# Windowed attention by half query tiles, and the rounding of half of w_in on another engine

**Profile.** The page is one execution under the profiler, slowest core; times in us unless marked ns, Lnnn a source line. Parts: engine busy times, 40 slices in busy tenths (PEclk is TensorE's granted clock), DMA queues, the critical chain, the costliest instruction groups (busy, mean ns, idle before and its releaser), DMA issues.

```text
span 696.6 us, 12379 instructions
## 1 busy us (share of the span) xinstructions
PE 687.4 (99%) x3496; PEld 560.1 (80%) x3497; DVE 367.1 (53%) x831; ACT 214.4 (31%) x503; POOL 443.8 (64%) x280
## 2 busy tenths in 40 slices
PE   7999999999999999999999999999999999999997
PEld 5777788888888888888887888888888888888885
DVE  6788532222353224542476665656556566565654
ACT  7899442222332223222341211211112111121111
POOL 8899879500003100039869889979994999976372
PEclk9999999999999999999999999999999999999999
DMA  8565485000112101145283698597877887867677
GB/s 240 176 207 218 159 305 208 1 0 1 24 26 82 52 0 22 26 151 194 85 333 111 202 309 279 176 315 223 264 267 243 269 280 265 269 194 220 200 245 259
DMA packets 89602, 123.61 MB, mean 177 GB/s; under 512 B 26848, under 2 KB 55648, under 8 KB 89056
## 3 DMA queue, kind: packets, MB, share of 16 engines
q1 hardware_dynamic: 47616, 65.77, 29.6%
q10 hardware_dynamic: 38112, 44.84, 19.2%
q0 software_dynamic: 3840, 12.59, 5.6%
HBM read 81.74 MB, written 39.32 MB: 174 GB/s over the span
## 4 chain that ended last, share of the span: by engine, by line
PE 93%; ACT 3%; DVE 2%; DMA 0%; issue 0%; SPq 0%; DVEq 0%; ACTq 0%
PE bank L1861 24%; PE bank L1816 23%; PE bank L1677 19%; PE bank L1729 19%; PE bank L1632 3%; ACT arena L896 2%; PE bank L1594 2%; PE bank L1623 2%; PE bank L1828 1%; DVE arena L1164 1%; DMA arena<-in_k 0%; DVE arena L1186 0%; PE bank L1744 0%; PE bank L1839 0%; ACT arena L909 0%
## 5 line engine op out<-in xcount | busy, mean ns | idle before, releaser
L753 POOL TENSOR_TENSOR ring<-ring_raw,ring 128x2048 fp32r<-128x2048 f32 x32 | 147.7, 4617 | 2.5
L1861 PE MATMUL bank<-ring,hidT_hi 128*128 (+1 forms) x448 | 138.3, 390 | 0.0
L813 POOL DMA_INDIRECT sorted_x<-y_rows,arena x24 | 23.5, 979 | 173.4 <-issue 93.3
L751 POOL TENSOR_TENSOR ring<-ring_raw,ones 128x2048 fp32r<-128x2048 f32 x32 | 115.3, 3603 | 22.6 <-DMA ring_raw<-in_moe_w 22.6
L1816 PE MATMUL bank<-ring,xsT_hi 128*128 x464 | 124.5, 390 | 0.2 <-DVE xsT_lo L1371 0.2
L1729 PE MATMUL bank<-gated_hi,w_out_sb 128*128 128x512 f32 x384 | 118.4, 390 | 0.0
L1816 PEld LDWEIGHTS bank<-ring,xsT_hi 128*128 128x128 f32 x464 | 86.9, 188 | 18.9 <-issue 1.1
L1861 PEld LDWEIGHTS bank<-ring,hidT_hi 128*128 128x128 f32 x448 | 83.9, 188 | 17.4
L1237 DVE TENSOR_TENSOR bank<-bank,arena 128x512 f32<-128x512 f32 x48 | 33.4, 696 | 103.8 <-ACT arena L963 103.5
L1861 PE MATMUL bank<-ring,hidT_lo 128*128 (+1 forms) x224 | 87.2, 389 | 0.0
L1729 PEld LDWEIGHTS bank<-gated_hi,w_out_sb 128*128 128x128 f32 x384 | 71.9, 188 | 14.9
(11 more groups left out here) (226 smaller groups left out, 994.4 us busy)
## 6 DMA issues: line engine op xcount, KB each, us to landing
ring_raw<-in_moe_w SPq DMA_DIRECT2D x48, 512.0 KB, 5.6
hid_by_lane<-hid ACTq DMA_DIRECT2D x28, 512.0 KB, 4.1
hid_lanes<-hid_by_lane ACTq DMA_DIRECT2D x28, 512.0 KB, 4.5
ring_raw<-in_moe_w SPq DMA_DIRECT2D x8, 1024.0 KB, 6.4
sorted_y<-ys ACTq DMA_DIRECT2D x30, 256.0 KB, 3.9
xs<-sorted_x ACTq DMA_DIRECT2D x100, 64.0 KB, 3.4
sorted_y<-zeros SPq DMA_DIRECT2D x1, 4864.0 KB, 25.8
arena<-in_k SPq DMA_DIRECT2D x7, 520.0 KB, 6.2
```

The lines of the kernel that those rows point to most:

```text
L751: pool.tensor_tensor(hi, raw, one_like(raw), ALU.mult).then_inc(rounded, 1)
L753: ins = pool.tensor_tensor(lo, raw, hi.bitcast(F32), ALU.subtract)
L813: pool.indirect_dma_start(out=sorted_x[:, :], out_offset=bass.IndirectOffsetOnAxis(ap=row_at[k][:, kk:kk + 1], axis=0), in_=y_rows_all[:, ...
L1861: last = pe.matmul(bank[into][:, :], x[:, c * P:(c + 1) * P], ring[:, bass.ds(at * 2 * WE + (w + CH * FE + c * DM), DM)], start=c == 0 and ...
```

**Starting point.**

| | before |
|---|---|
| median of the timed runs | 699.33 us (698.46 to 699.74) |
| the profiled execution's own time | 698.35 us |
| its span | 696.6 us |
| TensorE busy | 687.4 us (99%) |
| GpSimd, VectorE, ScalarE busy | 443.8, 367.1, 214.4 us |
| granted TensorE clock, mean | 0.999 |

**Task.**

```python
# q, k, v: (2, 8, 768, 64); n_sink 4, window 128
scores = scale * np.matmul(q, k.transpose(0, 1, 3, 2))
rel = pos[:, None] - pos[None, :]
keep = (pos < n_sink) | ((rel >= 0) & (rel < window))
scores = np.where(keep, scores, -1e9)
a = np.exp(scores - np.max(scores, axis=-1, keepdims=True))
a = a / (np.sum(a, axis=-1, keepdims=True) + 1e-09)
x = np.matmul(a, v)                      # then reshaped to (1536, 512)
...
h = x @ w_in                             # w_in: (512, 2048)
x = (h - np.tanh(h)) @ w_out             # w_out: (2048, 512)
...
# per token: the best 2 of 8 experts by noisy logits, out += weight * (relu(x @ w1[e]) @ w2[e])
```

**Change tried.** Each query tile of 128 is handled as two halves of 64 queries. A half sees two half tiles of keys ("wide", 128 keys that lie before it or with it) and, in a second product, one more half tile and the four sinks (68 keys): 196 columns in place of 260. Keys are laid out in memory as twelve half tiles, each followed by the sinks. The folding of the two triangles is gone: the 128 wide columns and the 68 others are transposed separately, ScalarE copies the wide ones, VectorE the others without a mask, and each is multiplied with its own rows of the values (`v_rows`, `v_half`). GpSimd no longer adds halves or scales sinks apart. GpSimd rounds the first half of w_in (eight pieces), which ScalarE did. The masks are built anew, the loads of keys, values and w_in are reordered, and two warm-up matmuls of seven are dropped.

```diff
-WARM = 7
+WARM = 5
...
-    SEG = 3 * P + 2 * n_sink
-    KEYS = WIN + 2 * SEG
-    SC = WIN + 2 * n_sink
+    HALVES = 2 * QT
+    HKEYS = D + n_sink
+    SEEN = P + HKEYS
+    SC = -(-SEEN // 16) * 16
...
             def split_w_in(j):
                 piece = slice(j * WIDE, (j + 1) * WIDE)
 
-                pool.wait_ge(w_in_rounded, j + 1)
+                if j < PAIRS:
+                    pool.wait_ge(w_in_loaded[j // 2], 16)
+                    pool.tensor_tensor(w_in_hi[:, piece], w_in_flat[:, piece], one_like(w_in_flat[:, piece]),
+                                       ALU.mult).then_inc(w_in_first_rounded, 1)
+                    pool.wait_ge(w_in_first_rounded, j + 1)
+                else:
+                    pool.wait_ge(w_in_rounded, j - PAIRS + 1)
                 pool.tensor_tensor(w_in_lo[:, piece], w_in_flat[:, piece], w_in_hi[:, piece].bitcast(F32),
                                    ALU.subtract).then_inc(w_in_split, 1)
...
-                lo, hi = max(2, 3 * half), 3 * half + 3
-
-                pool.wait_ge(exp_done, 2 * QT * p + QT * (half + 1))
-                own = probs[b][:, lo:hi, :, W0 + P:W0 + WIN].rearrange("p i u c -> p (i u) c")
-                back = probs[b][:, lo:hi, :, W0:W0 + P].rearrange("p i u c -> p (i u) c")
-                pool.tensor_tensor(own, own, back, ALU.add).then_inc(combined, 1)
+                lo, hi = max(1, 3 * half), 3 * half + 3
                 pool.wait_ge(inv_ready, 2 * p + half + 1)
...
+                rows = probs[b][:, lo:hi, :, 0:SEEN].rearrange("p i u c -> p (i u) c")
+                pool.tensor_tensor(rows, rows, row_inv[b][:, 2 * lo:2 * hi, None].to_broadcast([P, 2 * (hi - lo), SEEN]),
                                    ALU.mult).then_inc(probs_ready, 1)
-                for i in range(lo, hi):
-                    at = 0 if i % 2 == 0 else W0 + WIN
-                    last = pool.tensor_tensor(sink_probs[b][:, :, i - 2, 0:n_sink], probs[b][:, i, :, at:at + n_sink],
-                                              row_inv[b][:, 2 * i:2 * i + 2, None].to_broadcast([P, 2, n_sink]), ALU.mult)
-                last.then_inc(sinks_ready, 1)
...
             def probs_out(p, g):
 
                 act.wait_ge(turned, 6 * p + 2 * g + 1)
-                if g < 2:
-                    act.copy(probsT[g][:, 0:3, :].rearrange("p a q -> p (a q)"),
-                             turn_bank[0][:, 0:3 * P]).then_inc(probs_act, 1)
-                else:
-                    act.copy(probsT_both[:, :, 2 * QT - 1, :],
-                             turn_bank[0][:, 0:2 * P].rearrange("p (u q) -> p u q", u=2)).then_inc(probs_act, 1)
+                act.copy(wideT[:, :, g * WIN:(g + 1) * WIN],
+                         turn_bank[0][:, :].rearrange("p (u c) -> p u c", u=2)).then_inc(probs_act, 1)
...
-                for j in range(W_IN_FROM[p], W_IN_FROM[p + 1]):
-                    round_w_in(j)
...
             def probs_out(p, g):
 
-                if p == 0 and g == 0:
-                    dve.wait_ge(turn_masks_ready, 2)
                 dve.wait_ge(turned, 6 * p + 2 * g + 2)
-                n = 2 if g == 0 else 3
-                home = probsT_both[:, :, 3:5, :] if g == 0 else (
-                    probsT[g - 1][:, 5:11, :].rearrange("p (i l) q -> p i l q", l=2))
-                both_parts = turn_bank[1][:, 0:n * P].rearrange("p (i q) -> p i q", q=P)
-                dve.tensor_tensor(home, both_parts[:, :, None, :].to_broadcast([P, n, 2, P]),
-                                  turn_mask[:, None, :, :].to_broadcast([P, n, 2, P]), ALU.mult).then_inc(probs_dve, 1)
+                lo, hi = max(1, 2 * g), 2 * g + 2
+                dve.tensor_copy(halfT[0:HKEYS, :, (lo - 1) * P:(hi - 1) * P],
+                                turn_bank[1][0:HKEYS, 0:2 * (hi - lo) * P].rearrange("p (u c) -> p u c", u=2)
+                                ).then_inc(probs_dve, 1)
...
-                at, w = cols(i)
-                for u in range(2):
-                    if at_tile >= 2:
-
-                        pe.wait_ge(scores_masked, 2 * (at_tile - 2) + u + 1)
-                    rows = slice(D * u, D * u + D)
-                    pe.matmul(score_bank[2 * (i % 2) + u][:, at:at + w], qT[b][rows, i * P:(i + 1) * P],
-                              kT[b][rows, keys(i):keys(i) + w], start=True, stop=True).then_inc(scores_ready, 1)
+                for wide in (True, False):
+                    for half in range(2):
+                        for u in range(2):
+                            if at_tile >= 2 and wide and half == 0:
+
+                                pe.wait_ge(scores_masked, 2 * (at_tile - 2) + u + 1)
+                            rows, queries = slice(D * u, D * u + D), slice(D * half, D * half + D)
+                            lhs = qT[b][rows, i * P + D * half:i * P + D * half + D]
+                            home = score_bank[2 * (i % 2) + u]
+                            if wide:
+                                t = 0 if i == 0 else i - 1 + half
+                                last = pe.matmul(home[queries, 0:P].rearrange("q (h k) -> q h k", h=2), lhs,
+                                                 kT[b][rows, 2 * t:2 * t + 2, 0:D], start=True, stop=True,
+                                                 skip_group_check=True)
+                            elif i > 0:
+                                last = pe.matmul(home[queries, P:SEEN], lhs, kT[b][rows, 2 * i - half, :],
+                                                 start=True, stop=True, skip_group_check=True)
+                            if half == 1 and wide == (i == 0):
+                                last.then_inc(scores_ready, 1)
...
-                for to, out_of, blocks in ((0, probs_act, plain), (1, probs_dve, masked)):
+                for to, out_of in ((0, probs_act), (1, probs_dve)):
...
+                    tiles = range(max(to, 2 * g), 2 * g + 2)
+                    for j, i in enumerate(tiles):
...
+                        for u in range(2):
+                            at = (u * len(tiles) + j) * P
+                            if to == 0:
+                                last = pe.transpose(turn_bank[0][:, at:at + P], probs[b][:, i, u, 0:P], ident[:, :])
+                            else:
+                                last = pe.transpose(turn_bank[1][0:HKEYS, at:at + P], probs[b][:, i, u, P:SEEN], ident[:, :])
                     last.then_inc(turned, 1)
...
+            def values(p, half, v_of, rows, src, turned_rows_of, q_from, q_to, shift, start=False):
+
+                at = half * HALF_S
                 for u in range(2):
...
+                    last = pe.matmul(attn_bank[half][D * u:D * u + D, q_from - at:q_to - at],
+                                     v_of[p % 2][0:rows, src, D * u:D * u + D],
+                                     turned_rows_of[0:rows, u, q_from - shift:q_to - shift],
+                                     start=start, stop=False, skip_group_check=True)
                 return last
...
+            def attend(p, half):
+
+                at, end = half * HALF_S, (half + 1) * HALF_S
+                for i in range(QT):
+                    q_from = max(at, 0 if i == 0 else i * P + D)
+                    q_to = min(end, (i + 1) * P + D)
+                    if q_from < q_to:
+                        values(p, half, v_rows, P, i, wideT, q_from, q_to, 0, start=q_from == at)
+                for i in range(max(1, 3 * half), 3 * half + 3):
+                    for h in range(2):
+                        last = values(p, half, v_half, HKEYS, 2 * i - h - 1, halfT, i * P + h * D, i * P + h * D + D, P)
+                last.then_inc(attn_ready, 1)
```

More of the change, by code:

```diff
@@ L74, in build @@
     SK = 32
-    SEG = 3 * P + 2 * n_sink
-    KEYS = WIN + 2 * SEG
-    SC = WIN + 2 * n_sink
-    W0 = n_sink
+    HALVES = 2 * QT
+    HKEYS = D + n_sink
+    SEEN = P + HKEYS
+    SC = -(-SEEN // 16) * 16
+    assert window == P and n_sink <= D
     assert 2 * D == P and H // 2 == CH and QT == 6 and KB == CH and KB * SK == P and 2 * E <= SK and TOK % BLK == 0 and n_sink <= SK and window <= P
@@ L115, in build @@
         zeros = sb("zeros", [P, DM])
-        mask_far = sb("mask_far", [P, SC])
-        mask_one = sb("mask_one", [P, WIN])
+        mask_far = sb("mask_far", [P, SEEN])
+        mask_one = sb("mask_one", [P, SEEN])
         mask_zero = sb("mask_zero", [P, P])
-        turn_mask = sb("turn_mask", [P, 2, P])
         exp_warm = sb("exp_warm", [P, 1])
@@ L154, in build @@
         WIDE = WE // (2 * PAIRS)
+        W_IN_PAIRS = (2, 4, 5, 6)
         W_IN_FROM = (0, 0, 0, 1, 2, 3, 4, 6, 8)
@@ L180, in build @@
         qT = [part([S]) for b in range(2)]
-        kT = [part([KEYS]) for b in range(2)]
+        kT = [part([HALVES, HKEYS]) for b in range(2)]
+        used[0] = max(used[0], W_OUT_GROUPS[2][1] * 2 * DM - 2 * QT * 2 * SC)
         qk_end = used[0]
@@ L186, in build @@
         assert W_OUT_GROUPS[1][1] * 2 * DM <= qk_end + QT * 2 * SC
```

(175 more changed lines are left out.)

5 lines of the change are left out of this document (removed).

**Forecast.** TensorE was taken as the chain through the attention and after: +4 to +8 us over seven pairs, less 2 to 4 us back where ScalarE leads, net about +3 us, giving 702.5 us, from 692 to 711.

**Effect.** The kernel needs nearly the same time, 0.42% more.

| | before | after |
|---|---|---|
| median of 15 runs each | 698.26 us (697.35 to 700.48) | 700.52 us (696.69 to 705.87) |
| ratio, with its 95% interval | | 1.0042 (1.0026 to 1.0058) |
| profiled execution, its span | 698.35, 696.6 us | 703.68, 701.9 us |
| mean granted clock in the runs after | | 0.989 to 0.999 |

The change made the kernel 0.42% slower. The profiled execution lies above the median, so its losses are larger than the usual ones. The runs after are spread over 9 us and mostly follow the clock: the fastest, 696.69 us, had 0.999; the two slowest, 705.41 and 705.87 us, had 0.989 and 0.992.

What follows compares the result with a forecast made beforehand.

Steps and rivals of the forecast that it cites:

- the score products: Attention on TensorE: a group of two query tiles takes 1.40 us, three groups cost 0.9 us more per pair.
- the transposes: Attention on TensorE: transposes go from 16 to 22, costing 0.66 us more per pair.
- the products with the values: Attention on TensorE: columns fall from 1,920 to 1,408 a head, saving 0.95 us a pair if paid by columns alone.
- The two-at-a-time reading: Score products on TensorE: only two instructions overlap, as eight of 260 columns took 1.08 us, not 1.79 us singly.
- four quarters at once: Rival for score products: all four overlap, group about 0.7 us, kernel near 692 us; chance of faster 0.35.
- the attention's gain or loss reaches the end: After the attention the chain stays on TensorE, so its gain or loss should reach the end nearly whole.
- ScalarE's relief: One 0.60 us cast less per steady pair, 0.50 us exponentials up to a quarter shorter; 2 to 4 us back where ScalarE leads.

**Why the prediction came out right, and where it was wrong.**

The forecast was 702.5 us (692 to 711), slower by about 3 us: on TensorE the score products, the transposes and the products with the values were to cost 4 to 8 us more over seven pairs of heads, and less work on ScalarE was to give 2 to 4 us of it back. Measured were 700.52 us and a ratio of 1.0042 (1.0026 to 1.0058), 2.9 us. That direction and size came out right is luck. TensorE's row of products became shorter, 8.24 us a pair in place of 8.86 us; the loss came from the loads, which the forecast did not cost.

**The main cause, shown.** It is the load queue at the start, in which the keys that TensorE needs next stand behind other loads. From 8 to 17 us 1,217 packets of 512 B to 2 KB moved, against 32 before; the new loads of the values come in rows of 512 B. The loads moved at 135 GB/s in place of 244, three 16 KB loads took 1.53 to 2.89 us each to issue in place of at most 0.73 us, and the third pair's scores, which wait for its keys, began at 21.49 us in place of 19.36 us. TensorE stood idle for about 3 us, its clock fell to the 1.2 GHz level, and it worked 5 us at half rate. With the second pair's values and the small loads of the router and the noise moved back in the queue, and nothing else, the third pair began at 17.64 us and the kernel took 697.60 us, ratio 0.9985. That is 0.57%, 4.0 us, and turns the loss into a small gain. That the values' packets are the ones to blame is inferred: the small loads stood in the same place before the change, but the run moved both.

**The second cause, shown with its remedy, its mechanism inferred.** In the last pair TensorE stopped for 2.61 us (2.34 us with the start's loads moved) in the middle of a row of products, where no semaphore stands. With the start's loads moved, moving the 2 MB load of the second half of w_in behind the last pair's values as well took the ratio from 0.9985 (697.60 us) to 0.9946 (694.44 us), 2.7 us, and the profiled execution no longer had that stop. I put the stop down to TensorE's instruction supply, for three reasons. A pair now takes 183 matmul instructions and 185 weight loads, against 85 and 86. The stops lie at the same places in TensorE's instructions in every kernel: with matmuls and weight loads counted through the traces, behind the 705th, the 1,473rd, the 2,241st or the 2,497th, which are 256 or a multiple of 256 apart. In the kernel before, TensorE has no stop at these places. And each stop ends 2.2 to 2.9 us after a 16 KB load on the instruction queue began (at 69.66 us for the stop that ended at 72.50 us). The Trainium skill, "Runtime: NRT & Kernel Launch", section "Instruction fetch mechanics", says that instructions are refilled in blocks of 16 KiB, 256 instructions, and that this is mostly hidden; size and spacing agree with the trace (0.02 MB a load, stops multiples of 256 apart), "hidden" does not hold here.

The traces also show that the instruction load came late. In the two kernels with the long stop it began 7.3 us after the one before it (at 62.34 and 69.66 us, and at 55.72 and 63.01 us); in the three with the 2 MB moved elsewhere (to the end, or to the fourth pair), 4.0 to 4.3 us after. Why it waited was not measured, and the 2 MB is not alone in it: with the rounding back on ScalarE and w_in's first half in its old load order, the stop was only 0.42 us with the 2 MB in its place, and with the 2 MB loaded last the profiled execution had two other stops, of 0.87 and 1.04 us.

**The step that failed: the score products.** The forecast let only two products overlap, from the old rows, and made a group of two tiles 1.40 us, +0.9 us a pair. It took 0.83 us (37.00 to 37.83), against 1.08 us before. Its sixteen products are 32 instructions; at 0.11 us for those of 128 columns and 0.058 us for those of 68 they would take 2.7 us singly, so about three ran at a time. Over a pair the scores fell from 3.02 us (0.86 + 2 x 1.08) to 2.40 us (0.74 + 2 x 0.83). The two-at-a-time reading came from products that each filled half the array, and such products can't show more. The forecast had named the other case as its rival, four quarters at once, with 0.7 us a group. The Trainium skill, "TensorEngine Tiling (Array Packing)", section "Tiling Modes", lists 64x64 as four independent tiles; the trace agrees in that more than two ran at once, though 0.83 us is not quite four.

**The steps that held.** Transposes: +0.66 us a pair forecast; they went from 2.20 us (2 x 0.70 + 0.80) to 2.87 us (seen undisturbed as 0.59 + 0.22 and twice 0.59 + 0.44). Products with the values: -0.95 us forecast (-0.97 by its own figures), less up to 0.5 us for 94 more instructions at up to 5 ns each, a price that no row gave; they went from 3.63 to 2.86 us, -0.77 us. The 0.2 us that are missing there, put on the 24 more products alone, would be 8 ns each, an estimate. With the scores' true -0.6 us the three parts fall by 0.7 us, and the pair by 0.62 us: in the remaining 0.1 us TensorE waits for VectorE. That the attention's gain or loss reaches the end was right as well: in the kernel with the rounding back and the start's loads moved, the dense layers began 4.15 us earlier than before the change, and the profiled execution's span was 4.1 us shorter (692.5 against 696.6 us).

**ScalarE's relief, half right.** Its exponentials of 196 columns took 0.45 us in place of 0.50 us, a tenth less and not up to a quarter, and its copies of the transposed probabilities grew from 0.37 and 0.46 us to 0.57 us each. With the casts of w_in left on it, the last two pairs took 8.87 and 8.86 us, no less than the 8.86 us before the change; the relief near the end comes from the casts alone. In the first two pairs the relief is small: with the start's loads moved, ScalarE's stretch of the chain there took 10.1 us (5.05 to 15.17) in place of 10.8 us (6.03 to 16.83). The third pair's scores then began 1.7 us earlier than before the change, 0.9 us of it because the first scores began at 3.77 us in place of 4.68 us.

**The account.** The attention by halves with the start's loads in a better order and the rounding on ScalarE gave 695.27 us, ratio 0.9957: a gain of 3.0 us. GpSimd's rounding with its load order, which puts a 512 KB piece of w_in right ahead of the last pair's queries, keys and the 2 MB and brings the long stop, took back 0.28% (0.9985 - 0.9957), 2.0 us, and the load queue at the start 0.57%, 4.0 us: 0.42%, 2.9 us slower in all. The rounding by itself is not to blame: with the 2 MB load moved behind the last values, the kernel with the rounding on GpSimd took 694.44 us. The forecast left out both losses: it costed engines, and no load.

**Also tried.** The 2 MB moved forward to the fourth pair put it ahead of the next pair's keys, which then landed after 12.34 us, and the kernel took 704.60 us. With the start's loads moved as well, the keys landed after 10.29 us and the kernel took 699.79 us. Where the loads stand in the queue moved the time by as much as 4.0 us, more than the 3.0 us that the attention gives.

**What to carry to other kernels.**

When a change alters the layout of an operand, cost its loads as well: packets and their size, how long the issuing engine is held, and what stands behind them in the same queue, above all what the matrix engine needs next. A matrix engine that waits can pay twice, with the wait and with the half clock behind it: here it did after the wait of some 3 us at the start, and not behind the stop of 2.61 us in the changed kernel, where the granted clock stayed at 1.00. And an overlap read from products that use half of the array is no bound for products that use a quarter.

**What the runs showed of the hardware that was not expected.**

- Four products on quarters of the array overlap about three at a time: 32 instructions in 0.83 us.
- TensorE can stop in a row of products with nothing to wait for that the profile shows: 2.61, 2.34, 1.04, 0.87 and 0.42 us in these traces, each ending 2.3 to 2.9 us after a 16 KB instruction load began, and each at one of four places in its instructions that are 256 or a multiple of 256 apart.
- The clock can fall when the idle time is over: with the start's loads moved back, TensorE stood from 63.42 to 65.76 us, ran at 0.91 on average until 67 us, and at half rate from 67 to 70 us, all that time busy.
- One 16 KB load can hold the issuing engine for 2.89 us when the queue is full of small packets; before the change the three loads took 0.51 to 0.73 us.
